# Running the attention and the softplus network side by side on one core: 256-token pairs in shared slots

## The chip, the cores and the metric

The kernel runs on one core of one Trainium2 chip. The metric is the device time of one execution in microseconds (us); "us" and "time" mean that everywhere below. The engines are named as in the profile: PE is TensorE (PEld its weight loads), DVE is VectorE, ACT is ScalarE, POOL is GpSimd, SP is SyncE, which here only issues transfers.

## What is computed

Three stages follow one another. A linear attention with a complex decay (2 sequences, 8 heads, 768 steps, head size 48) gives 1536 rows of 384 numbers. A network of width 2048 with a softplus is applied to each row, and then four networks ("experts") of width 1024 with a ReLU, weighted by given probabilities.

```python
def _attn_ref(q, k, v, a_re, a_im):                 # each (2, 8, 768, 48)
    mag = np.sqrt(a_re * a_re + a_im * a_im)
    scale = np.minimum(mag, 0.999) / (mag + 1e-06)
    a_re_n, a_im_n = (a_re * scale, a_im * scale)
    for t in range(S):
        ar, ai = (a_re_n[:, :, t, :, None], a_im_n[:, :, t, :, None])
        new_re = ar * S_re - ai * S_im
        new_im = ar * S_im + ai * S_re
        kv = np.einsum('bhd,bhe->bhde', k[:, :, t], v[:, :, t])
        S_re, S_im = (new_re + kv, new_im)
        y[:, :, t] = np.einsum('bhd,bhde->bhe', q[:, :, t], S_re)

def _moe_ref(x, w_in, w_out):                       # x (1536, 384), w_in (384, 2048)
    h = x @ w_in
    g = np.maximum(h, 0.0) + np.log1p(np.exp(-np.abs(h)))
    return g @ w_out

def _moe2_ref(x, domain_probs, w1, w2):             # w1 (4, 384, 1024)
    p = domain_probs / (domain_probs.sum(-1, keepdims=True) + 1e-09)
    for e in range(E):
        h = np.maximum(x @ w1[e], 0.0)
        out += p[:, e:e + 1] * (h @ w2[e])
```

## The kernel before

The work is done in three blocks, one behind the other, with a barrier between them.

**Attention.** The 1536 tokens are 12 chunks of 128 (six of each sequence). For each chunk the decays are turned into logarithms and angles (some 30 element-wise operations on 128x384 tiles on ACT, DVE and POOL), summed along time by a matmul with a triangular matrix, turned back by Exp and Sin, and multiplied into q and k. PE then transposes q and k (`L490`), forms the scores (`L508`), the output from the carried state (`L469`) and from the scores (`L474`), and the new state (`L480`). The function `pipeline` runs 15 periods in which five chunks are in different stages at once; a period's instructions stand in an order written by hand on each engine, tied by counting semaphores, and each engine executes its own in order. ACT needs two function tables and switches twice in a period (`L240`, `L271`).

**A check and a slow path** that runs only where a decay is too strong; with these inputs it is skipped.

**The networks.** `token_blocks` runs six weight stages (two halves of the softplus network, four experts), each over three blocks of 512 tokens, each over eight slices of 128 hidden columns. A tile is one slice for one block: `hidden` is nine matmuls (three parts of the row, each as high x low, low x high and high x high halves in fp32r) into one PSUM bank of 128x512, and nine more carry the activated tile into the three banks of `o_bank`, three tiles later (`LAG`). A softplus tile goes DVE `minus_abs` (`L833`), ACT `exp_of` (`L787`), ACT `log_of` (`L791`), DVE `add_relu` (`L839`), ACT `hi_of` (`L796`), DVE `lo_of` (`L845`). An expert tile needs ACT `L811` and DVE `L888` alone. There are 48 softplus tiles and 96 expert tiles. Weights come 256 KB at a time into `stg`, and POOL splits them into a high and a low half (`L137`, `L140`).

Of the kernel before, what the change touches and what calls it, by code (L numbers as in the profile page):

```python
# [24 lines left out]
LAG = 3  # L36
# [3 lines left out]

MAG_MAX = 0.999
MAG_EPS = 1e-6
# [5 lines left out]
PIECE = WCOLS // CHUNKS  # L48
PIECES = WCOLS // PIECE
NSTG = PIECES // NTB  # L50
FIRST, LAST = 32, 0

def build(nc, qn, kn, vn, ar, ai, consts, dp, weights, out):
    with ExitStack() as ctx:
# [3 lines left out]
        def sem(name):  # L59
            return ctx.enter_context(nc.semaphore(name))  # L60

        xh = sb("xh", [P, KC, TOK], F32R)
        xl = sb("xl", [P, KC, TOK], F32R)
        wh = [sb("wh0", [P, WCOLS], F32R)]
        wl = [sb("wl0", [P, WCOLS], F32R)]
        stg = sb("stg", [P, NSTG, PIECE])
        unit = sb("unit", [P, 1])
        sum_guard = sb("sum_guard", [P, 1])
        rs = sb("rs", [P, TOK])  # L70

        att = ExitStack()
        (t_q, t_k, t_v, t_ar, t_ai, t0, t1, t2, t3, t4, t_sin, t_cos) = [sb(n, [P, 2, DM], F32, att) for n in (
            "t_q", "t_k", "t_v", "t_ar", "t_ai", "t0", "t1", "t2", "t3", "t4", "t_sin", "t_cos")]
        qp = sb("qp", [P, H, 2, D], F32, att)
        kp = sb("kp", [P, 2, H, 2, D], F32, att)
# [3 lines left out]
        ys = sb("ys", [P, DM], F32, att)  # L81
        state = sb("state", [2 * D, DM], F32, att)
        rounded = sb("rounded", [P, DM], F32, att)
        cst = sb("cst", [P, 2 * P + CHUNKS + 4], F32, att)

        ends = sb("ends", [1, CHUNKS, DM], F32, att)
        least, any_strong = sb("least", [1, 1], F32, att), sb("any_strong", [1, 1], mybir.dt.int32, att)

        turned_k, at_step = sb("turned_k", [D, H, P], F32, att), sb("at_step", [D, 2 * P - 1], F32, att)  # L90
        pick, put = sb("pick", [P, D], F32, att), sb("put", [D, P], F32, att)
        att.close()
# [3 lines left out]

        wh.append(sb("wh1", [P, WCOLS], F32R))
        wl.append(sb("wl1", [P, WCOLS], F32R))
        NH = 4  # L100
        acc = sb("acc", [P, KC, TOK])
        gh = sb("gh", [P, NH, TB], F32R)
        gl = sb("gl", [P, NH, TB], F32R)
        sp = sb("sp", [P, 2, TB])
        gf = sb("gf", [P, 2, TB])
        dpe = sb("dpe", [P, TB])
        share = sb("share", [P, TB])
        ones = sb("ones", [P, 6])
        log_bias = ones[:, 0:1]
        yo = sb("yo", [P, KC, TB])  # L110

        loaded_c, state_zero, w_hi, w_used = sem("loaded_c"), sem("state_zero"), sem("w_hi"), sem("w_used")
        first_w = [sem(f"first_w{i}") for i in range(2)]
        loaded_w = [sem(f"loaded_w{i}") for i in range(NSTG)]

        def first_of(w):
            return w[:, 0:KC * FS].rearrange("p (k f) -> p k f", k=KC)

        def second_of(w):
            return w[:, KC * FS:WCOLS].rearrange("p (f d) -> p f d", f=NF)  # L120

        def heads(t, s):
            return t[:, s, :].rearrange("p (h d) -> p h d", d=D)

        def carry_row(dve, t, b, c, s, name):

            row = t[FIRST:FIRST + 1, s, :]
            if isinstance(c, int) and c == 0:
                dve.tensor_copy(row, row).then_inc(done[name], 1)
                return  # L130
            dve.scalar_tensor_tensor(row, b[LAST:LAST + 1, 0:DM], keep[FIRST:FIRST + 1, bass.ds(c, 1)], row,
                                     ALU.mult, ALU.add).then_inc(done[name], 1)

        def split_piece(pool, buf, i, slot, count):

            cs = bass.ds(i * PIECE, PIECE)
            pool.tensor_tensor(wh[buf][:, cs], stg[:, slot, :], unit[:].broadcast_to([P, PIECE]),  # L137
                               ALU.mult).then_inc(w_hi, 1)
            pool.wait_ge(w_hi, count + 2)
            pool.tensor_tensor(wl[buf][:, cs], stg[:, slot, :], wh[buf][:, cs].bitcast(F32),  # L140
                               ALU.subtract).then_inc(w_used, 1)

        decay_check = sem("decay_check")

        done = {n: sem(n) for n in (
            *[f"{n}{j}" for n in ("ld_ar", "ld_ai", "ld_q", "ld_k", "ld_v", "ends") for j in range(2)],
            "re2", "im2", "m2", "lnm2", "rmag", "clip", "lnclip", "lneps", "logr", "row_l", "sum_l", "exp_l", "exp_nl",
            "mag0", "magerr", "magfix", "mag", "absre", "den", "lnden", "rden0", "denerr", "rden", "tan", "neg",  # L150
            "atan", "signed", "theta", "row_p", "sum_p", "round", "frac", "abs", "sin", "cos", "q_e", "k_e",
            "q_re", "q_im", "k_re", "k_im", "tq0", "tk0", "tq1", "tk1", "qt0", "kt0", "qt1", "kt1", "a0", "a1",
            "am0", "am1", "y", "ys", "kv", "state", "kept", "yt", "xh", "xl")}

        def wait(eng, name, count):

            if not isinstance(count, int) or count > 0:
                eng.wait_ge(done[name], count)

        def landed(eng, name, c, s):  # L160

            eng.wait_ge(done[f"{name}{s}"], 8 * (c - s) + 16)

        def pipeline(eng, period):

            def stages_of(i):
                return i < CHUNKS - 1, i < CHUNKS, 1 <= i <= CHUNKS, 2 <= i <= CHUNKS + 1, i >= 3
            for i in range(4):
                period(i, i % 2, stages_of(i))
            with eng.Fori(2, CHUNKS // 2 - 1) as pair:  # L170
                for j in range(2):
                    period(pair * 2 + j, j, (True,) * 5)
            for i in range(CHUNKS - 2, CHUNKS + 3):
                period(i, i % 2, stages_of(i))

        with ExitStack() as ps:
            bank = [ps.enter_context(nc.psum_tensor(f"bank{i}", [P, 512], F32)) for i in range(8)]
            b_l, b_p, b_tr, b_y, b_st = bank[0], bank[1], bank[2:6], bank[6], bank[7]

            block = ps.enter_context(nc.Block())  # L180

            @block.sync
            def _(sy):
                def load(t, src, c, s, name):
                    sy.dma_start(t[:, s, :], src[bass.ds(c, 1), :, :]).then_inc(done[f"{name}{s}"], 16)

                def period(i, s, which):
                    squares, decays, phases, scores, outputs = which
                    if squares:
                        wait(sy, "neg", i)  # L190
                        load(t_ar, ar, i + 1, 1 - s, "ld_ar")
                        wait(sy, "tan", i)
                        load(t_ai, ai, i + 1, 1 - s, "ld_ai")
                    if decays:

                        if not isinstance(i, int) or i > 1:
                            sy.wait_ge(w_used, i - 1)
                        sy.dma_start(stg[:, s, :], weights[0, :, bass.ds(i * PIECE, PIECE)]
                                     ).then_inc(first_w[s], 16)
                    if phases:  # L200
                        wait(sy, "q_im", i - 2)
                        wait(sy, "q_re", i - 2)
                        load(t_q, qn, i - 1, 1 - s, "ld_q")
                        wait(sy, "k_im", i - 2)
                        load(t_k, kn, i - 1, 1 - s, "ld_k")
                    if phases:

                        wait(sy, "exp_l", i)
                        sy.dma_start(ends[:, bass.ds(i - 1, 1), :], t2[LAST:LAST + 1, 1 - s, :].unsqueeze(1)
                                     ).then_inc(done[f"ends{1 - s}"], 16)  # L210
                    if scores:
                        wait(sy, "kv", i - 3)
                        load(t_v, vn, i - 2, s, "ld_v")
# [804 lines left out]
```

## Time and profile before

| | |
|---|---|
| median of 3 runs (lowest, highest) | 846.11 us (845.89 to 848.02) |
| the profiled execution | 849.79 us, span 848.1 us |
| mean granted clock of PE in it | 0.924 |
| busy share: PE, PEld, DVE, ACT, POOL | 93%, 77%, 49%, 34%, 40% |
| chain that ended last | PE 70%, DVE 1% of the span |

The span is the time from the first to the last instruction; the execution is 1.7 us longer. The shares are means over blocks with different limits: the attention block ends at 243 us, the softplus tiles at 443 us, the expert tiles at 844 us. The granted clock is the share of full speed (2.4 GHz) that PE was allowed; its levels are 1.0 and 0.5.

### The profile page before, as it was taken

The numbers are of one execution on the slowest core, as the hardware profiler recorded it, in microseconds if no ns is written. First come the engines' busy times: TensorE is split into PE (matmuls) and PEld (weight loads), VectorE is DVE, ScalarE is ACT, GpSimd is POOL, SyncE is SP. The second block draws the span as 40 slices with busy tenths as digits, with TensorE's granted clock in tenths as the row PEclk, the third lists the DMA queues.
The fourth block names the chain that finished last, engine by engine and source line by source line (L and its number), as shares of the span: only waits on it lengthen the run. The fifth ranks groups of instructions, "written<-read, shape, count | busy, mean of one in ns | idle before, by whom it ended". The sixth has DMA issues, their size and how long they took to land.

```text
span 848.1 us, 10474 instructions
## 1 busy us (share of the span) xinstructions
PE 786.7 (93%) x3636; PEld 655.8 (77%) x3636; DVE 417.4 (49%) x624; ACT 290.7 (34%) x487; POOL 337.2 (40%) x275
## 2 busy tenths in 40 slices
PE   0489888899989999999999999999999999999998
PEld 0278778789968888788888888888888888888886
DVE  4989998988635757656553212122122122121222
ACT  5666655656334444345442111111111111111110
POOL 1665565445237173490005063361452442620210
PEclk9976775756769999999999999999999999999999
DMA  3222311230022211131001020120110201000111
GB/s 90 75 60 67 109 60 59 59 91 29 19 81 95 75 49 49 33 94 37 0 0 38 13 63 12 50 62 14 49 37 26 63 24 39 12 13 0 50 32 54
DMA packets 22627, 39.94 MB, mean 47 GB/s; under 512 B 2880, under 2 KB 10688, under 8 KB 22592
## 3 DMA queue, kind: packets, MB, share of 16 engines
q1 hardware_dynamic: 20768, 33.20, 13.0%
q0 software_dynamic: 1824, 6.29, 2.3%
q8 instruction: 20, 0.33, 0.2%
q14 instruction: 15, 0.12, 0.0%
HBM read 37.10 MB, written 2.36 MB: 47 GB/s over the span
## 4 chain that ended last, share of the span: by engine, by line
PE 70%; DVE 1%; issue 0%; DVEq 0%
PE h_bank L911 12%; PE h_bank L913 12%; PE h_bank L912 12%; PE o_bank L962 11%; PE o_bank L957 11%; PE o_bank L959 11%; PE o_bank L913 0%; PE o_bank L911 0%; PE o_bank L912 0%; DVE gl L845 0%; DVE acc L859 0%; DVE yo L903 0%; DVE acc L905 0%; DVE sp L833 0%; DVE gf L839 0%
## 5 line engine op out<-in xcount | busy, mean ns | idle before, releaser
L888 DVE SCALAR_TENSOR_TENSOR gl<-h_bank,gh 128x512 fp32r<-128x512 f32 x96 | 66.4, 692 | 294.8 <-ACT gh L811 294.8
L911 PE MATMUL h_bank<-xh,wl 128*128 (+1 forms) x432 | 171.8, 398 | 3.5 <-DVE ones L823 3.5
L811 ACT ACTIVATE gh<-h_bank 128x512 fp32r<-128x512 f32 x96 | 57.5, 599 | 337.0 <-PE h_bank L913 337.0
L913 PE MATMUL h_bank<-xh,wh 128*128 (+1 forms) x432 | 171.0, 396 | 0.0
L912 PE MATMUL h_bank<-xl,wh 128*128 (+1 forms) x432 | 170.2, 394 | 0.0
L957 PE MATMUL o_bank<-gh,wl 128*128 128x512 f32 x423 | 120.1, 392 | 0.0
L959 PE MATMUL o_bank<-gh,wh 128*128 128x512 f32 x423 | 120.1, 392 | 0.0
L962 PE MATMUL o_bank<-gl,wh 128*128 128x512 f32 x423 | 119.6, 391 | 0.2 <-DVE gl L845 0.2
L140 POOL TENSOR_TENSOR wl<-stg,wh 128x512 f32 (+1 forms) x72 | 96.6, 1341 | 9.6 <-POOL wh L137 7.6
L911 PEld LDWEIGHTS h_bank<-xh,wl 128*128 128x128 f32 x432 | 81.5, 189 | 22.4 <-issue 3.8
L913 PEld LDWEIGHTS h_bank<-xh,wh 128*128 128x128 f32 x432 | 81.5, 189 | 20.0
L137 POOL TENSOR_TENSOR wh<-stg,unit 128x512 f32 (+1 forms) x72 | 82.8, 1150 | 34.4 <-DMA stg<-weights 18.5
L912 PEld LDWEIGHTS h_bank<-xl,wh 128*128 128x128 f32 x432 | 81.6, 189 | 19.0
L957 PEld LDWEIGHTS o_bank<-gh,wl 128*128 128x128 f32 x423 | 79.3, 188 | 18.4
L959 PEld LDWEIGHTS o_bank<-gh,wh 128*128 128x128 f32 x423 | 79.5, 188 | 18.2
L962 PEld LDWEIGHTS o_bank<-gl,wh 128*128 128x128 f32 x423 | 79.4, 188 | 17.9 <-DVE gl L845 0.6
L744 POOL TENSOR_TENSOR acc<-yo,acc 128x1536 f32 (+1 forms) x8 | 28.1, 3513 | 141.7 <-DVE yo L863 141.7
L833 DVE TENSOR_SCALAR sp<-h_bank 128x512 uint32<-128x512 uint32 x48 | 33.0, 687 | 75.0 <-PE h_bank L913 75.0
L787 ACT ACTIVATE sp<-sp 128x512 f32<-128x512 f32 x48 | 30.4, 632 | 102.6 <-DVE sp L833 102.6
L759 POOL TENSOR_TENSOR share<-dpe,rs 128x512 f32<-128x512 f32 x12 | 15.5, 1290 | 103.6 <-DVE acc L861 69.8
L508 PEld LDWEIGHTS bank<-qt,kt 96*128 96x128 f32 x192 | 29.4, 240 | 20.4 <-issue 20.4
L508 PE MATMUL bank<-qt,kt 96*128 96x128 f32 x192 | 31.4, 332 | 14.3 <-DVE kt L409 14.3
(107 smaller groups left out, 1010.5 us busy)
## 6 DMA issues: line engine op xcount, KB each, us to landing
stg<-weights SPq DMA_DIRECT2D x72, 256.0 KB, 2.7
dpe<-dp POOLq DMA_DIRECT2D x15, 256.0 KB, 3.6
t_ar<-re_rows SPq DMA_DIRECT2D x12, 192.0 KB, 2.4
t_ai<-im_rows SPq DMA_DIRECT2D x12, 192.0 KB, 2.5
t_q<-q_rows SPq DMA_DIRECT2D x12, 192.0 KB, 3.6
t_k<-k_rows SPq DMA_DIRECT2D x12, 192.0 KB, 3.7
t_v<-v_rows SPq DMA_DIRECT2D x12, 192.0 KB, 2.6
yo<-dp POOLq DMA_DIRECT2D x3, 768.0 KB, 4.8
```

The costliest lines, as they stand in the source:

```text
L137: pool.tensor_tensor(wh[buf][:, cs], stg[:, slot, :], unit[:].broadcast_to([P, PIECE]), ALU.mult).then_inc(w_hi, 1)
L140: pool.tensor_tensor(wl[buf][:, cs], stg[:, slot, :], wh[buf][:, cs].bitcast(F32), ALU.subtract).then_inc(w_used, 1)
L508: mm = pe.matmul(b_tr[hh][:, h * P:(h + 1) * P], kt[:, 4 * hh + h, :], qt[:, 4 * hh + h, :], start=True, stop=True)
L811: act.activation(gh[:, f % NH, :], h_bank[f % NH][:], ACT.Relu).then_inc(g_hi, 1)
L833: dve.tensor_scalar(sp[:, f % 2, :].bitcast(U32), h_bank[f % NH][:].bitcast(U32), 0x80000000, None, ALU.bitwise_or).then_inc(e_in, 1)
L888: dve.scalar_tensor_tensor(gl[:, f % NH, :], h_bank[f % NH][:], 0.0, gh[:, f % NH, :].bitcast(F32), ALU.max, ALU.subtract).then_inc(g_read ...
L911: pe.matmul(dst, wt_l, in_h, start=start, stop=False)
L912: pe.matmul(dst, wt_h, in_l, start=False, stop=False)
L913: return pe.matmul(dst, wt_h, in_h, start=False, stop=stop)
L957: pe.matmul(o_bank[:, j, :], l2[:, f, j * P:(j + 1) * P], g_h, start=f == 0, stop=False)
L959: pe.matmul(o_bank[:, j, :], h2[:, f, j * P:(j + 1) * P], g_h, start=False, stop=False)
L962: mm = pe.matmul(o_bank[:, j, :], h2[:, f, j * P:(j + 1) * P], g_l, start=False, stop=f == NF - 1)
```

## The change

The barrier between attention and softplus network goes. The attention works on six pairs: a pair is the same 128-token chunk of both sequences, 256 tokens in all, and most element-wise operations of a pair are one instruction on 128x768. The softplus network works on the 256 tokens of a pair at a time: 16 tiles of 128x256 per pair, 96 in all, with both weight halves kept in SBUF (a ring of 16 pieces). All engines run one list of slots `g`. Slots -24 to -1 are a lead-in; slots 0 to 95 hold one softplus tile each; slots 96 to 191 one expert tile each. Pair p's attention is cut into 24 stages, stage s in slot 16p-24+s, so that in slots 0 to 79 the attention of later pairs stands in the same slots as the softplus tiles of earlier ones; stages 16 to 23 of one pair share slots with stages 0 to 7 of the next. Within a slot the order is fixed on each engine:

```python
# ACT                                             # DVE
for g in range(-LEAD, TILES):                     for g in range(-LEAD, TILES):
    if 0 < g <= S_TILES:                              if 0 < g <= S_TILES:
        hi_of(g - 1)                                      add_relu(g - 1)
    ...  # row halves for the experts                 ...  # row halves for the experts
    for p, s in stages_at(g):                         for p, s in stages_at(g):
        attention(p, s)                                   attention(p, s)
    for j in PIECES_AT.get(g, ()):                    if 0 <= g < S_TILES:
        hi_piece(j)                                       minus_abs(g)
    if 0 <= g < S_TILES:
        act.wait_ge(e_in, g + 1)          # from minus_abs(g)
        act.activation(sp..., ACT.Exp)
        act.wait_ge(e_exp, g + 1)
        act.activation(sp..., ACT.Ln, bias=one)   # add_relu(g) waits for it
# PE
for g in range(-LEAD, TILES):
    ahead = 0 < g < S_TILES and g % SF == LAG + 1
    if g >= 0 and not ahead:
        hidden(g)
    for p, s in stages_at(g):
        if s in (16, 20):
            y_turn(p, (s - 16) // 4)
        attention(p, s)
    if 0 <= g < S_TILES and g % SF == LAG:
        hidden(g + 1)
    if g >= LAG:
        outputs(g - LAG)
```

Other moves: `lo_of` of a softplus tile goes from DVE to POOL (256 columns); the high half of the weights from POOL to ACT (`hi_piece`, 128x768), the low half stays on POOL (`lo_piece`); a piece is 384 KB in two transfers. `NH` is 3 PSUM banks for `hidden` instead of 4. The stages, with their ACT and DVE work for a later pair (pair 0 does it in two halves of 384 up to stage 11):

```text
 s  ACT                                   DVE
 0  2 Square                              -
 1  Ln (m2)                               m2
 2  Exp, Ln                               halfmin, mag0, logr
 3  -                                     row_l, magerr, mag
 4  Abs                                   den
 5  Ln, Exp, then per chunk 2 Exp, 1 row  -
 6  -                                     denerr, rden, tan
 7  table, Arctan, table                  neg
 8  -                                     signed, theta, row_p
 9  -          (PE: 2 sums along time)    -
10  -                                     round, frac, round, frac
11  table, Abs, Sin, Sin, table           -
12, 15  -                                 2 products for q (chunk 0; 1)
13, 17  2 copies of turned q              2 copies of turned k
14, 18  -  (PE: scores)                   2 masked scores
15, 19  copy of y (PE: y, new state)      state
16, 20  xh (PE: y turned)                 xl
```

POOL has the bound and the product for k in stage 6, the product for q in 7 and the four products of the turned k in 12 and 13. PE turns q and k in stages 12 and 13 (16 and 17 for the second chunk). The probabilities of the experts are now normalised once on a 12-partition tile and read back through DRAM. The expert tiles, their order and their matmuls stay as they were.

## Rows read from the trace of the kernel before

**Rows 1.** Busy time, clock and DMA of the three blocks and the tail

```profile
0.00:243.10 243.10, 185.82 (x1044) 168.24 (x1045) 199.99 (x321) 138.58 (x244) 114.38 (x102) 0.74 0.21 63
243.10:443.40 200.30, 200.08 (x856) 162.21 (x857) 122.73 (x166) 93.84 (x148) 81.19 (x67) 0.99 0.17 54
443.40:844.00 400.60, 400.60 (x1737) 325.39 (x1735) 93.33 (x136) 58.26 (x96) 141.65 (x106) 1.00 0.11 33
844.00:848.10 4.10, 0.23 (x2) 0.00 (x0) 1.38 (x2) 0.00 (x0) 0.00 (x0) 1.00 0.34 128
```

**Rows 2.** Timeline of one softplus tile on DVE and ACT (start, length)

```profile
345.17 0.69 DVE L833 TENSOR_SCALAR sp<-h_bank 128x512 uint32<-128x512 uint32 x1 [2.31 <-PE h_bank L913]
...
345.78 0.68 DVE L839 SCALAR_TENSOR_TENSOR gf<-h_bank,sp 128x512 f32<-128x512 f32 x1
345.90 0.63 ACT L787 ACTIVATE sp<-sp 128x512 f32<-128x512 f32 x1 [2.30 <-DVE sp L833]
...
346.56 0.73 ACT L791 ACTIVATE sp<-sp,ones 128x512 f32<-128x512 f32 x1
...
347.19 0.60 ACT L796 CAST gh<-gf 128x512 fp32r<-128x512 f32 x1
```

**Rows 3.** Groups by line, attention block: DVE and one of POOL (busy, mean ns)

```profile
L409 DVE COPY kt<-bank 96x512 f32<-96x512 f32 x24 | 15.5, 677 | 1.9 <-PE bank L490 1.9
L375 DVE TENSOR_TENSOR qp<-t_q,t_cos 128x384 f32<-128x384 f32 x12 | 13.8, 1153 | 0.1
L311 POOL TENSOR_TENSOR kp<-t_k,t_sin 128x384 f32<-128x384 f32 x12 | 12.7, 1055 | 0.0
L432 DVE SCALAR_TENSOR_TENSOR t<-t 128x384 f32<-128x384 f32 x12 | 7.4, 614 | 0.4
L419 DVE TENSOR_SCALAR rounded<-bank 128x384 f32<-128x384 f32 x12 | 6.5, 545 | 1.1 <-PE bank L502 1.1
L360 DVE TENSOR_SCALAR t<-t 128x384 f32<-128x384 f32 x12 | 4.3, 360 | 0.7
```

**Rows 4.** Groups by line, attention block: ACT

```profile
L271 ACT ACT_TABLE_LOAD x13 | 16.7, 1283 | 0.2
L233 ACT COPY qt<-bank 96x512 f32<-96x512 f32 x24 | 13.8, 574 | 19.8 <-PE bank L490 19.8
L247 ACT ACTIVATE t<-t,cst 128x384 f32<-128x384 f32 x12 | 7.2, 600 | 0.0
L245 ACT ACTIVATE t<-t 128x384 f32<-128x384 f32 x12 | 6.3, 523 | 0.4
L254 ACT ACTIVATE t<-bank 128x384 f32<-128x384 f32 x12 | 5.6, 469 | 0.0
```

**Rows 5.** Timeline of PE in the attention block, both clock levels

```profile
46.82 3.65 PE L474 MATMUL bank<-t_v,am 128*128 128x48 f32 x16 [1.47 <-DVE am L440]
...
216.38 1.06 PE L490 MATMUL bank<-cst,kp 128*96 128x128 f32 x4
...
224.25 1.95 PE L474 MATMUL bank<-t_v,am 128*128 128x48 f32 x16
226.04 1.52 PE L480 MATMUL bank<-t_v,kp 128*96 128x48 f32 x16
227.41 0.62 PE L490 MATMUL bank<-cst,qp 128*96 128x128 f32 x4
...
229.50 1.95 PE L508 MATMUL bank<-qt,kt 96*128 96x128 f32 x16
231.29 1.88 PE L469 MATMUL bank<-state,qt 96*128 96x48 f32 x16
```

**Rows 6.** Timeline of PE, two matmuls of a 512-column tile

```profile
249.11 0.39 PE L912 MATMUL h_bank<-xl,wh 128*128 128x512 f32 x1
249.34 0.40 PE L913 MATMUL h_bank<-xh,wh 128*128 128x512 f32 x1
```

**Rows 7.** Timeline of the start: constants, POOL and DVE at once

```profile
6.04 1.28 ACT L240 ACT_TABLE_LOAD   x1 [1.63 <-DMA cst<-consts]
...
7.34 0.61 ACT L243 ACTIVATE t<-t,cst 128x384 f32<-128x384 f32 x1
...
9.61 1.05 POOL L137 TENSOR_TENSOR wh<-stg,unit 128x512 fp32r<-128x512 f32 x1
9.69 1.38 DVE L388 TENSOR_TENSOR t<-t 128x384 f32<-128x384 f32 x1 [2.63 <-POOL t L322]
```

More of the change, by code:

```diff
@@ L35 @@
 NE = 4
-LAG = 3
 NS1 = 2048 // FS
@@ L104, in build @@
[L104 to L132, printed above, removed]
@@ L147, in build @@
-        done = {n: sem(n) for n in (
[L148 to L153, printed above, removed]
+        ys = am[:, 0:KC, :].rearrange("p h t -> p (h t)")
@@ new lines, in build @@
+        s_o = ps.enter_context(nc.psum_tensor("s_o", [P, KC, TB], F32))
+        ps.close()
+        done = {n: sem(n) for n in (
+            *[f"{n}{j}" for n in ("ld_ar", "ld_ai", "ld_q", "ld_k", "ld_v") for j in range(2)],
+            "end_p", "end_l", "re2", "im2", "m2", "lnm2", "rmag", "lneps", "mag0", "halfmin", "logr", "row_l", "magerr",
+            "mag", "absre", "den", "lnden", "rden0", "sum_l", "exp_l", "exp_nl", "bound", "denerr", "rden", "tan", "k_e", "neg",
+            "atan", "q_e", "signed", "theta", "row_p", "sum_p", "round", "frac", "absf", "sin", "cos", "k_re", "k_im",
+            "q_re", "q_im", "tq0", "tk0", "tq1", "tk1", "qt0", "kt0", "qt1", "kt1", "a0", "a1", "am0", "am1", "y", "ys",
+            "kv", "state", "yt", "xh", "xl")}
@@ new lines, in before, with landed, heads, stages_at @@
+        def before(p):
+            return p + 1 if p else 0
+        def landed(eng, name, p, cs):
+            if p == 0 and cs.start == 1:
+                eng.wait_ge(done[f"{name}1"], 16)
+            else:
+                eng.wait_ge(done[f"{name}0"], 16 * (p + 1))
+        def heads(t, c):
+            return t[:, c, :].rearrange("p (h d) -> p h d", d=D)
+        def stages_at(g):
+            return [(p, g - (SF * p - LEAD)) for p in range(PAIRS) if 0 <= g - (SF * p - LEAD) < SPAN]
+        def first_of(w, j):
+            return w[:, j % RING, 0:KC * P].rearrange("p (k f) -> p k f", k=KC)
@@ new lines, in slow_act, with step @@
+        def slow_act(act):
+            act.wait_ge(stored, STORED)
+            act.preload_act_table_set("natural_log_exp_and_others")
+            with act.Fori(0, CHUNKS) as c:
+                act.wait_ge(g_vec, c * G_CHUNK + (G_START + 3))
+                act.activation(g_r, g_x, ACT.Ln, bias=ln_bias).then_inc(g_log, 1)
+                act.wait_ge(g_log, c + 1)
+                act.activation(g_r, g_r, ACT.Exp, scale=-0.5).then_inc(g_exp, 1)
+                def step(p, u):
+                    act.wait_ge(g_y, c * P + u + 1)
+                    act.copy(pick[:], ident[:, bass.ds(p, 1)].broadcast_to([P, D])).then_inc(g_pick, 1)
+                    act.copy(put[:], at_step[:, bass.ds(p * -1 + (P - 1), P)]).then_inc(g_put, 1)
+                time_steps(act, step)
+            for tb in range(NTB):
+                for i in range(SF):
+                    act.wait_ge(s_in, tb * SF + (i + 1))
+                    act.activation(s_sp[:], s_sp[:], ACT.Exp).then_inc(s_exp, 1)
+                    act.wait_ge(s_exp, tb * SF + (i + 1))
+                    act.activation(s_sp[:], s_sp[:], ACT.Ln, bias=one).then_inc(s_log, 1)
```

1639 lines of the change are left out of this document (894 added, 745 removed).

## The prediction

> **What bounds the kernel now.** First the windows by block [rows 1]: attention 243.1 us, softplus tiles 200.3, expert tiles 400.6, tail 4.1. In the last two blocks PE is busy for the whole window at full clock: 48 tiles in 200.3 us and 96 in 400.6 are 4.17 us each, 18 matmuls of 0.23 us [rows 6]. In the attention block DVE is busy for 200.0 of 243.1 us, and PE for 185.8, but at a mean granted clock of 0.74. The chain of waits runs on PE from 243 us to the end; in front of it DVE sets the pace, 16.7 us per chunk (200.0 / 12). So the change is aimed at a real gap: per pair of chunks DVE sets some 33 us, then PE sets another 33 (200.3 / 6), and neither needs the other's engine much. The second reading is the timeline of one softplus tile [rows 2]: of its 4.17 us ACT waits 2.30 and DVE 2.31, so the string of four operations between them costs nothing now. After the change it is what I look at first.
>
> **The fixed string in a slot.** On each engine the slot's attention stands between two links of one string: DVE add_relu(g-1), [attention], minus_abs(g), then ACT Exp(g), Ln(g), then add_relu(g) on DVE. ACT in turn does hi_of(g-1), [attention], Exp(g). Both engines run in order, so no attention work can slide past, and a slot costs the string plus what the slot's attention adds on the slower side. Sizes at 256 columns: DVE from PSUM takes 0.545 at 384 [rows 3] and 0.69 at 512 [rows 2], 1.1 ns a column, so 0.41; ACT takes 0.523 at 384 [rows 4] and 0.63 at 512 [rows 2], 0.85 ns a column, so 0.41, and 0.51 for the Ln with its bias. The second DVE operation starts 0.08 before the first ends, a hand-over takes 0.04 [rows 2]. The string: 0.33 + 0.41 + 0.04 + 0.41 + 0.04 + 0.51 + 0.04 = 1.8 us. With ACT's side (add_relu 0.41, hi_of 0.39, then Exp and Ln, hand-overs) it is the same 1.8.
>
> **PE in a slot.** A weight load with its matmul comes every 0.112 us where few columns move (16 in 1.95 less the last one's tail [rows 5]), and every 0.231 with 512 columns [rows 6]. 256 columns lie between; alone they are 256 / 2.4 GHz = 0.107, next to the lower row. I take 0.115, 2.07 us a tile; the bounds are 2.0 and 4.17. Attention adds per chunk, at full clock [rows 5]: turning 16 x 0.11 = 1.8, scores 1.8, state 1.75, scores x v 1.8, new state 1.4, two sums 1.3, y 0.3, so 10.2, and 20.4 a pair. PE alone would need 16 x 2.07 + 20.4 = 53.5 us per 16 slots.
>
> **What attention adds, slot by slot.** A 768-wide DVE operation from SBUF is 0.614 [rows 3] plus 384 x 1.1 ns, about 1.0 as a link of a chain, 0.9 without dependence; ACT 0.523 + 0.33 = 0.85, 0.75 when the next overlaps, 0.93 with a bias; a table load 1.28 [rows 4].
> Stages 8 to 15 (no other pair beside): signed, theta, row_p 3.0; sums 0.2; round and frac 4 x 0.55 = 2.2; stage 11: two table loads, Abs, Sin, Sin 5.1, and 0.75 for the copy of the rows for the experts, 5.9; then stages 12 to 15, where each waits for PE, which has its own tile's 18 matmuls in between. There PE alone needs 4 x 2.07 + 8.4 = 16.7, and with the waits (q turned only after POOL's 2 products of 1.06 [rows 3], the state behind all of y) I get 3.5 + 6.2 + 3.8 + 6.9 = 20.4. Sum with four strings: 7.2 + 11.3 + 20.4 = 38.9; at least 35.2.
> Stages 16 to 23 beside 0 to 7 of the next pair: xh and two Squares 1.9; copies of q and k, m2, Ln 3.6; Exp, halfmin, mag0, logr (masking beside) 3.6; state, row_l, magerr, mag 4.9; xh, Abs, den 2.6; Ln, Exp, four Exp from PSUM at 0.47 [rows 4] less overlap and two rows 3.9; denerr, rden, tan 3.0; two table loads and Arctan 3.5. That is 27.0, without the waits for PE 24.4; with eight strings 41.4, at least 38.8.
> So 16 slots take some 80 us where PE needs 53.5 and the kernel before 66.7 (33.4 + 33.3). The string, 16 x 1.8 = 29, is paid in series with the attention; before, it lay under PE.
>
> **The sum.** Slots 0 to 79 hold the first group five times and the second four: 5 x 38.9 + 4 x 41.4 = 360 less 0.7 (no copy in the first); the eight slots with stages 16 to 23 alone 22; slots 80 to 95 without attention 16 x 2.07 + 0.5 for each of six weight pieces on ACT, 37. That is 419.
> Two additions. POOL and DVE hold each other up where DVE reads two SBUF operands: DVE's 384-wide product took 1.38 instead of 0.56 while POOL ran [rows 7], and L375 has a mean of 1.153 [rows 3]. POOL now has a lo_of in every slot; I add 0.8 for each of some five slots per pair with several such DVE operations: 20 us; bounds 0 and 45. PE has gaps of some 3 us in stages 5 to 8 and 11; in the attention block of before, with gaps too, the mean clock was 0.74 [rows 1], and at the low level 16 matmuls took 3.65 instead of 1.95 [rows 5]. That hurts only stages 12 to 19, where PE is waited for; half clock all through would cost 18 us a pair. I take 2, so 10; bounds 0 and 90. Softplus with attention: 449 us; the bounds are 385 (5 x 35.2 + 4 x 38.8 + 20 + 34) and 554 (419 + 45 + 90).
> Lead-in: pair 0 runs with nothing to cover it. The constants are now the fifth transfer instead of the third; ACT started at 6.04 [rows 7], now about 7. Stages 1 to 11 in halves of 384, by the same rows, with three weight copies on ACT, come to 27 us; stages 12 to 15 of the first chunk (products 2.2, turning 2 to 3.5, copies 0.6, scores 2, mask 1.3, y and state 3.3 to 5) 13; the last eight lead-in slots hold the second group without the string, 27. Sum 74, bounds 64 and 85 (ten weight pieces, loaded through two buffers, fall in the last ten slots too).
> Experts: the same 96 tiles, PE-bound with ACT and DVE far from it [rows 1]: 400.6. Tail 4.1, and 1.2 for twelve transfers in place of three: 5.3.
> Span 74 + 449 + 400.6 + 5.3 = 929, against 848.1, and 930.7 with the 1.7 around it, against 849.8. The profiled execution is 3.7 above the median of the runs, so 927 on the scale of 846.11: 9.6% slower.
>
> What I cost at nothing: lo_of on POOL (0.8 a slot, POOL 40% busy now), the weight splits during the expert tiles (ACT has over 340 us free there [rows 1]), the probabilities through DRAM (needed only when the first expert block ends, some 33 us after slot 96).
>
> **A rule of the skill against a row.** ACT switches tables four times a pair. A load takes 1.283 [rows 4], and the next operation begins 0.02 behind it, 7.34 after 6.04 + 1.28 [rows 7]; so I paid 1.3 each. The Trainium skill ("ScalarE: Activation LUTs", What ACT_TABLE_LOAD costs) puts a drain of about 1.38 us beside each load. Were that so here, 20 switches in slots 0 to 95 would add, as an estimate from that page, 28 us, and the time would be 955. The row shows no such gap.
>
> **The rivals.**
> *PE-bound, faster.* If the string and the attention overlap after all, PE sets slots 0 to 95: 96 x 2.07 + 5 x 20.4 = 301; with 70 of lead-in the span is 777, the time 775. For it speaks that no engine is full by count (DVE, the busiest beside PE, had 16.7 us a chunk in the attention block [rows 1]). Against it, that they have it in series. It decides from this point: lead-in and slots together must stay under 443.4, so with 74 of lead-in, 80 slots with attention must average below (369 - 37) / 80 = 4.2 us; I get 4.8 without additions.
> *Everything at its low bound, near break-even.* No collisions, no waits for PE: 64 + 385 + 406 = 855 span, time 853.
> *The clock falls.* Half clock in most of stages 12 to 19: about 60 more than forecast, 987. The clock row of before (0.74) speaks for it, the denser matmuls against it. The Trainium skill ("TensorE: Matmul & The Clock Gate", HAM oscillation) says that a matmul stream broken by waits is throttled again at each pause; the 0.74 agrees.
> *Narrow matmuls as dear as wide ones* (0.231): PE needs 96 x 4.17 + 102 = 502, time about 980. The 0.112 row speaks against it.
>
> **How the numbers follow.** Within 0.3% is what a measurement of this kernel can tell from no change. The forecast (span sums from 880 to 960) 0.50, the low bound 0.13, the clock 0.13, wide price 0.04, the PE-bound case 0.17 (775 to 843), and 0.03 for a result within 0.3%, out of the lower cases. So faster 0.17, same 0.03, slower 0.80. The range runs from 850, which takes in the low bound, to 1000, which takes in the clock case and leaves out the faster one and little above. The forecast's own range is 880 to 960.
>
> **What would show it.** In the changed profile the expert tiles should start near 523 us. In slots 0 to 79 Exp should wait for minus_abs in each slot, PE should wait for DVE, ACT and POOL (busy below 75% of these windows at full clock), and a slot should take near 5 us; slots 80 to 95 near 2.1. Matmuls of 256 columns should follow each other at 0.11 to 0.125. The lead-in should end between 64 and 85. I am wrong if the slots with attention average below 4.2 us, or if the chain of waits stays on PE's matmuls from slot 0 on.

## The result and the profile after

The changed kernel takes 925.73 us (923.21 to 926.30, median of 4 runs) against 846.0 beside it: 1.0932 times as long, interval 1.0905 to 1.0959. Forecast were 927 and 850 to 1000.

The windows of the changed kernel by block (start and end, length, busy time with instruction counts of PE, PEld, DVE, ACT, POOL, then granted clock, DMA share, GB/s): lead-in, slots 0 to 71, slots 72 to 79, slots 80 to 95, expert tiles, tail. Slots end with add_relu; slot 0 is taken to begin 5.1 us, a slot of stage 8, ahead of its own at 82.41.

```profile
0.00:77.30 77.30, 31.89 (x164) 24.17 (x164) 45.23 (x59) 45.98 (x73) 39.98 (x29) 0.88 0.44 132
77.30:458.20 380.90, 280.67 (x2020) 266.30 (x2021) 174.95 (x305) 189.80 (x349) 110.71 (x108) 0.83 0.08 24
458.20:483.90 25.70, 25.31 (x217) 25.05 (x216) 9.86 (x23) 12.82 (x29) 5.87 (x8) 1.00 0.01 2
483.90:519.90 36.00, 35.14 (x289) 34.78 (x288) 13.33 (x33) 25.40 (x55) 22.65 (x22) 1.00 0.18 56
519.90:919.50 399.60, 394.26 (x1752) 326.72 (x1750) 95.14 (x143) 77.24 (x124) 76.54 (x35) 1.00 0.13 39
919.50:923.80 4.30, 0.00 (x0) 0.00 (x0) 0.00 (x0) 0.00 (x0) 0.00 (x0) 0.50 0.09 26
```

Attention and softplus tiles, 443.4 us one behind the other [rows 1], take 519.9 side by side; the experts take what they took. In the second row no engine is full: PE 74%, DVE 46%, ACT 50%.

The groups by line of slots 0 to 79 (count, busy and mean, then idle time of the engine just before them and what ended it):

```profile
L711 ACT ACTIVATE sp<-sp,cst 128x256 f32<-128x256 f32 x80 | 40.7, 508 | 2.6
...
L844 DVE SCALAR_TENSOR_TENSOR sp<-h_bank,sp 128x256 f32<-128x256 f32 x80 | 34.0, 424 | 137.3 <-ACT sp L711 137.3
L709 ACT ACTIVATE sp<-sp 128x256 f32<-128x256 f32 x80 | 33.2, 416 | 107.8 <-DVE sp L839 107.5
L839 DVE TENSOR_SCALAR sp<-h_bank 128x256 uint32<-128x256 uint32 x80 | 33.2, 415 | 1.2 <-PE h_bank L1029 1.0
```

On the mean DVE waits for the Ln 1.7 us a slot (137.3 / 80) and ACT for minus_abs 1.3 (107.5 / 80); minus_abs itself hardly waits for PE (1.0 us in all). Before, DVE's wait for PE, and ACT's wait for DVE behind it, covered this string [rows 2]. The timeline of one slot (start, length; here the slot of stage 12), and three tile matmuls further on:

```profile
268.58 0.41 DVE L839 TENSOR_SCALAR sp<-h_bank 128x256 uint32<-128x256 uint32 x1
269.03 0.42 ACT L709 ACTIVATE sp<-sp 128x256 f32<-128x256 f32 x1 [0.86 <-DVE sp L839]
...
269.48 0.51 ACT L711 ACTIVATE sp<-sp,cst 128x256 f32<-128x256 f32 x1
270.01 0.42 DVE L844 SCALAR_TENSOR_TENSOR sp<-h_bank,sp 128x256 f32<-128x256 f32 x1 [1.02 <-ACT sp L711]
...
274.54 0.28 PE L1027 MATMUL h_bank<-xh,wl 128*128 128x256 f32 x1
274.65 0.28 PE L1028 MATMUL h_bank<-xl,wh 128*128 128x256 f32 x1
274.77 0.28 PE L1029 MATMUL h_bank<-xh,wh 128*128 128x256 f32 x1
```

From minus_abs to add_relu 1.43 us, and 0.35 from add_relu to the next minus_abs (253.77 to 254.12 in the slot of stage 9): 1.78. Matmuls of 256 columns follow each other at 0.12.

A slot is taken from one add_relu to the next. All 16 slots of the third period (slots 32 to 47), then six of them: stages 9, 10, 11, 12, 13, and the one of stage 19 with stage 3 of the next pair.

```profile
248.63:333.58 84.95, 63.58 (x462) 60.46 (x462) 39.51 (x68) 42.94 (x79) 23.13 (x23) 0.84 0.09 24
...
253.77:255.55 1.78, 1.78 (x6) 1.15 (x5) 0.76 (x2) 1.25 (x3) 0.73 (x1) 0.50 0.15 53
...
255.55:259.72 4.17, 4.17 (x31) 4.17 (x31) 2.89 (x6) 1.33 (x3) 0.74 (x1) 0.83 0.01 1
259.72:267.30 7.58, 3.08 (x24) 2.67 (x22) 1.72 (x3) 7.00 (x9) 0.74 (x1) 1.00 0.00 0
267.30:270.01 2.71, 0.00 (x0) 0.00 (x0) 1.69 (x4) 1.33 (x3) 1.77 (x2) 0.50 0.00 0
270.01:278.72 8.71, 7.46 (x53) 7.42 (x54) 2.13 (x5) 2.50 (x5) 3.74 (x5) 0.77 0.16 47
...
303.93:312.15 8.22, 8.22 (x50) 8.22 (x50) 4.18 (x7) 1.81 (x4) 0.73 (x1) 0.58 0.18 48
```

A slot with next to no attention is the string, 1.78. A period is 84.95 us; before, two chunks and their softplus tiles took 66.7.

### The profile page after: what moved, and what is told of

It is laid out like the page before. It is cut to its first block, busy times and chain, and to the rows that moved or that the text cites. A ratio compares the mean times of both kernels' runs of the same rounds, so it can differ in the third digit from the quotient of the medians.

```text
span 923.8 us, 11143 instructions
## 1 busy us (share of the span) xinstructions
PE 767.3 (83%) x4436; PEld 677.0 (73%) x4436; DVE 338.5 (37%) x560; ACT 351.2 (38%) x629; POOL 255.8 (28%) x201
## 4 chain that ended last, share of the span: by engine, by line
PE 67%; ACT 14%; DVE 10%; issue 7%; DMA 1%; POOL 1%; SPq 0%; DVEq 0%; ACTq 0%; POOLq 0%
PE h_bank L1027 9%; PE h_bank L1028 9%; PE h_bank L1029 9%; PE x_bank L1061 7%; PE x_bank L1055 7%; PE x_bank L1052 7%; DVE t L719 3%; ACT sp L711 2%; PE o_s L1052 2%; PE x_bank L1001 2%; PE o_s L1055 2%; PE o_s L1061 2%; PE x_bank L946 2%; PE x_bank L966 2%; ACT sp L709 2%
## 5 line engine op out<-in xcount | busy, mean ns | idle before, releaser
L1027 PE MATMUL h_bank<-xh,wl 128*128 128x256 f32 (+1 forms) x576 | 200.5, 348 | 24.3 <-DVE sp L844 23.3
L1028 PE MATMUL h_bank<-xl,wh 128*128 128x256 f32 (+1 forms) x576 | 198.6, 345 | 0.0
L1029 PE MATMUL h_bank<-xh,wh 128*128 128x256 f32 (+1 forms) x576 | 198.2, 344 | 0.0
L888 DVE SCALAR_TENSOR_TENSOR gel<-h_bank,geh 128x512 fp32r<-128x512 f32 x96 | 66.3, 691 | 286.7 <-ACT geh L702 286.7
L556 POOL TENSOR_TENSOR gl<-sp,gh 128x256 fp32r<-128x256 f32 x96 | 76.1, 793 | 303.9 <-ACT gh L688 303.9
L1027 PEld LDWEIGHTS h_bank<-xh,wl 128*128 128x128 f32 x576 | 114.6, 199 | 38.9 <-issue 14.6
L551 POOL TENSOR_TENSOR wl<-stg,wh 128x768 fp32r<-128x768 f32 x48 | 89.6, 1869 | 173.2 <-ACT wh L676 173.2
L1061 PE MATMUL x_bank<-gel,wh 128*128 128x512 f32 x279 | 78.4, 389 | 0.0
L1052 PE MATMUL x_bank<-geh,wl 128*128 128x512 f32 x279 | 78.4, 389 | 0.0
L1055 PE MATMUL x_bank<-geh,wh 128*128 128x512 f32 x279 | 78.4, 389 | 0.0
L1052 PE MATMUL o_s<-gh,wl 128*128 128x256 f32 x288 | 62.9, 331 | 4.5 <-DVE xl L879 4.5
```

Source lines behind the costliest of these rows:

```text
L551: pool.tensor_tensor(wl[:, j % RING, :], stg[:, j % 2, :], wh[:, j % RING, :].bitcast(F32), ALU.subtract).then_inc(w_lo, 1)
L556: pool.tensor_tensor(gl[:, g % NG, :], sp[:, g % NH, :], gh[:, g % NG, :].bitcast(F32), ALU.subtract).then_inc(g_lo, 1)
L888: dve.scalar_tensor_tensor(gel[:, g % NG, :], h_bank[g % NH][:], 0.0, geh[:, g % NG, :].bitcast(F32), ALU.max, ALU.subtract).then_inc(ge_l ...
L1027: pe.matmul(dst, w_l[:, k, :], xh[:, k, cols], start=k == 0, stop=False)
L1028: pe.matmul(dst, w_h[:, k, :], xl[:, k, cols], start=False, stop=False)
L1029: mm = pe.matmul(dst, w_h[:, k, :], xh[:, k, cols], start=False, stop=k == KC - 1)
```

## The experiments

All expectations name times of the whole kernel. "Period" is the same 16 slots in each kernel's trace. The kernel before, timed beside each group of experiments, had medians of 842.5 to 845.4 us (846.0 beside the changed kernel), so a difference of a few us between two experiments is read from the slots rather than from the times.

**1. The string first in the slot.** DVE does minus_abs(g), and ACT Exp and Ln of tile g, ahead of the slot's attention; nothing is left out.

```diff
 # DVE                                 # ACT
+minus_abs(g)                         +Exp(g), Ln(g)
 attention(p, s)                       attention(p, s)
-minus_abs(g)                         -Exp(g), Ln(g)
```

> Only the order within a slot is changed: DVE does minus_abs(g) right behind add_relu(g-1), ACT does Exp(g) and Ln(g) right behind hi_of(g-1), and the slot's attention comes after them on both. Theory (string and attention are paid in series, 1.78 us in each of 80 slots): the string then runs beside the other engine's attention; the slots without a wait for PE lose about 1 us each where DVE works and 0.6 where ACT works, so the 80 slots fall from 406 us to about 345 to 365 and the time to 865 to 885. Rival (PE, with its waits and its half clock, sets the slots): less than 15 us is gained, time above 910. The low clock must not come more often for that, since PE gets denser.

Measured 918.13 (916.47 to 919.29), in the rival's branch: my theory of what would undo the loss falls. A row of that kernel's waits by line (us in all, times, longest), and its period:

```profile
DVE sp L839 <- PE h_bank L1029: 92.4, 55, 7.3
```

```profile
238.48:319.25 80.77, 60.28 (x463) 57.05 (x462) 39.83 (x68) 41.88 (x80) 22.44 (x24) 0.89 0.09 25
```

minus_abs now waits 92.4 us for PE in 55 waits (the longest 7.3). It comes early on DVE, but hidden(g) still stands in PE's order behind the attention and the outputs of the slot before. What the slots of stages 5 (6.15 to 1.77), 7 and 11 give up, those of stages 8 (5.14 to 7.52), 12 and 13 take back. So a second theory, tried in experiments 5 and 6: string and PE's order hold each other, and both must move.

**2. The string without Ln.** Left out is the Ln, so the softplus is not computed.

```diff
-  act.activation(sp..., ACT.Exp).then_inc(e_exp, 1)
-  act.wait_ge(e_exp, g + 1)
-  act.activation(sp..., ACT.Ln, bias=one).then_inc(e_log, 1)
+  act.activation(sp..., ACT.Exp).then_inc(e_log, 1)
```

> The Ln of every softplus tile is left out (one ACT operation of 0.51 us and a hand-over of 0.04 in the string of each slot); everything else stays. Theory of the series: each of some 55 slots in which PE isn't waited for gets 0.5 us shorter, the others less, so 25 to 45 us go: 880 to 900. The 16 slots without attention gain nothing, as PE sets them at 2.1. Rival (PE sets the slots): the time stays above 915.

Measured 900.43 (899.20 to 903.96); the period of slots 32 to 47:

```profile
240.12:319.40 79.28, 61.29 (x462) 58.17 (x462) 40.06 (x69) 34.88 (x63) 23.08 (x23) 0.87 0.09 26
```

The time is 0.4 above the range. The slot of stage 9 falls from 1.78 to 1.24, that of stage 11 from 7.58 to 7.04, of stage 12 from 2.71 to 2.17: 0.54 each, the Ln and its hand-over. Slots that PE ends (stage 14, 3.94; stage 15, 6.88) stay. The period loses 5.7, not 16 x 0.54 = 8.6.

**3. Two thirds of the tile's matmuls.** Left out are low x high in `hidden` and high x high in `outputs`, 6 of 18 matmuls of each softplus tile.

```diff
-  pe.matmul(dst, w_h[:, k, :], xl[:, k, cols], ...)
+  if g >= S_TILES:
+      pe.matmul(dst, w_h[:, k, :], xl[:, k, cols], ...)
-  for i in range(KC):                       # w_h x g_h
+  for i in range(KC if g >= S_TILES else 0):
```

> Each softplus tile has 12 matmuls instead of 18: the product of the low half of the activations in the hidden layer and the product of the high halves in the output are left out. PE's work falls by 0.7 us in each of 96 slots. Theory of the series: only the slots in which PE is waited for (stages 12 to 15, 17 and 19, and the last 16) gain, 15 to 35 us in all: 890 to 910. Rival (PE sets the slots): all gain, 66 us or more: 860 or less.

Measured 902.13 (900.66 to 903.68), as the string theory has it. The slots that only add string and element-wise work stay (stage 8 at 5.15, stage 11 at 7.58); slots behind PE get shorter (stage 14 from 3.94 to 3.22, that of stage 19 with stage 3 from 8.22 to 6.86). The last 16 slots lose only 1.0 in all, as most of them then take the bare string (1.78) or the string with a weight piece (2.49).

**4. The low half of a tile on 16 columns.** Left out are 240 of 256 columns of `lo_of` on POOL after the first tiles.

```diff
-  pool.tensor_tensor(gl[:, g % NG, :], sp[:, g % NH, :], ...)
+  n = PT if g < NG else 16
+  pool.tensor_tensor(gl[:, g % NG, 0:n], sp[:, g % NH, 0:n], ...)
```

> POOL's lo_of of a softplus tile works on 16 columns instead of 256 after the first four tiles, so the low halves are stale: POOL's 0.8 us beside DVE in each slot all but goes. The forecast gave such collisions 20 us: if that is right, 905 to 912. If the collisions are smaller than forecast, as the slot of stage 4 (4.41 us, the undisturbed sum) suggests, 916 to 923. Should POOL's lo_of hold up more than DVE, as through PE's wait for the low half, below 900.

Measured 919.99 (918.42 to 924.64): the second branch. The slot of stage 8 falls from 5.14 to 4.75 and that of stage 6 of the next pair from 5.55 to 5.13, 0.8 a period, some 4 us in all. The difference of the times is 5.7 (925.73 - 919.99), but against the kernel before the two can't be told apart (1.0962, interval 1.0847 to 1.1076, against 1.0932). Either way POOL's operation in every slot costs far less than the 20 that I added for collisions.

**5. PE one tile ahead, alone.**

```diff
-  if g >= 0 and not ahead:
-      hidden(g)
+  if -1 <= g < TILES - 1:
+      hidden(g + 1)
```

> The order of the changed kernel, with TensorE alone issuing hidden(g+1) at the start of slot g. In the changed kernel the second half of a turn stands behind hidden(g) in the slots of stages 13 and 17. If that queue is part of why those slots took 8.2 to 8.7 us against 6.2 and 6.7 forecast, each loses 0.5 to 1.5 us and the kernel 5 to 15 us: 910 to 920 us. If the strings in the slots alone set the time, TensorE's order does nothing: 923 to 927 us.

Measured 924.40 (923.15 to 925.96), no change, the second branch: where the string ends the slot, an earlier tile is worth nothing. The slot of stage 13 stays long too, at 8.9 to 10.0.

**6. String first and PE one tile ahead:** the edits of 1 and 5 together.

> The string heads the slot, as in the first experiment (minus_abs ahead of the attention of the slot on VectorE, Exp and Ln ahead of it on ScalarE), and TensorE issues hidden(g+1) at the start of slot g, one slot early. If what held the first experiment was TensorE's order (hidden(g) queued behind the attention and the outputs of slot g-1: VectorE's minus_abs waited 92 us for it in all), that wait falls below 30 us, the slots of stages 1, 4, 5, 7 and 11 show the shared string again, and the time is 875 to 900 us. If the attention pair's own chain of waits is what fills the slots, the time stays over 908 us, because a gain in one slot reappears as a wait in the next.

Measured 885.63 (883.95 to 889.12), 1.0488 of before (1.0437 to 1.0540). Its waits and its period:

```profile
DVE sp L839 <- PE h_bank L1029: 5.6, 17, 0.6
```

```profile
231.38:305.93 74.55, 59.94 (x465) 56.68 (x464) 40.03 (x68) 41.90 (x80) 22.68 (x24) 0.93 0.09 28
```

The wait falls from 92.4 to 5.6. Alone, the two edits are worth 8 and 1 us; together 40. For this order of the string the second theory holds, and the slots of stages 5 and 7 are the bare 1.78.

**7. Attention alone.** Left out are minus_abs, Exp, Ln, all but 16 columns of add_relu and of both halves, and 13 of the 18 matmuls of a tile.

> The string is left out: no minus_abs, Exp or Ln, VectorE takes max of 16 columns for each softplus tile instead, hi and lo copy 16 columns, and TensorE does 5 of the 18 matmuls of a tile; the softplus experts are not computed. What is left is attention in the slots of the changed kernel. If the slots are attention plus a string of 1.8 us in series, 80 slots lose most of 1.8 us each where no TensorE wait takes it, and the last 16 fall from 2.2 to under 1.2 us: 740 to 775 us, with the slots of a pair summing to 51 to 60 us against 85. If the attention pair alone is a chain that long, the time stays over 800 us.

Measured 776.9 (773.7 to 778.53). The period, and the last 16 slots:

```profile
188.65:247.86 59.21, 41.97 (x255) 38.69 (x255) 28.96 (x54) 25.11 (x48) 15.28 (x24) 0.70 0.12 34
349.80:369.16 19.36, 13.29 (x84) 11.97 (x82) 3.56 (x18) 7.98 (x23) 12.12 (x22) 0.83 0.26 82
```

The period is in the range, the time 2 us above it: attention alone takes 59.2 of the 84.95 us, and the difference, 25.7, is 1.6 a slot (the matmuls left out are in it; experiment 9 parts them). The last 16 slots take 1.2 each, and the expert tiles run as before. PE had a lower clock here (0.70 against 0.84 in the period), so attention alone is rather long in this run: its turns take 6.6 us of the period's chain of waits against 3.6 in the changed kernel.

**8. The string over two slots, two ways.** In the first, minus_abs(g) heads slot g, Exp and Ln end it, add_relu(g) ends slot g+1, the halves follow at the head of slot g+2, and PE issues hidden one tile ahead. In the second, minus_abs(g) ends slot g, Exp and Ln head slot g+1, add_relu(g) ends it, and PE keeps the order of the change.

```diff
 # DVE, first way                      # DVE, second way
-add_relu(g - 1)                      -add_relu(g - 1)
+minus_abs(g)                          attention(p, s)
 attention(p, s)                       minus_abs(g)
-minus_abs(g)                         +add_relu(g - 1)
+add_relu(g - 1)
```

> The string is spread over two slots and TensorE runs ahead: minus_abs(g) heads slot g on VectorE (hidden(g) was issued in slot g-1), Exp and Ln stand at the end of slot g on ScalarE, add_relu(g) at the end of slot g+1 on VectorE, hi and lo of the tile at the head of slot g+2. No link waits in its own slot, so what is left of the 1.78 us is 0.7 us or less of VectorE's and 0.8 of ScalarE's own time, where these engines set the slot at all. If the serial string is the price of the change, a pair falls from the 75 us of the run with string first and TensorE ahead to 60 to 66 us (58 is what attention alone took) and the kernel to 810 to 850 us. If the slots of attention are as long as they are for TensorE's work and the clock, it stays near 880.

> The other way to spread it, with TensorE's order as in the changed kernel: minus_abs(g) at the end of slot g on VectorE, Exp and Ln at the head of slot g+1 on ScalarE, add_relu(g) at the end of slot g+1. If only the links' being in one slot cost the time, this is as good as the run above, within 10 us, in 815 to 855. If TensorE's order matters as it did with the string first (918 against 886 us), it stays 20 us or more behind.

Measured 930.32 (928.98 to 931.34) and 888.73 (885.88 to 893.03). Both miss. The first way's waits of PE and a PE row of its timeline, then the second way's waits of minus_abs for PE and its period:

```profile
PE h_bank L1031 <- DVE sp L848: 46.8, 26, 4.8
```

```profile
302.45 0.38 PE L1031 MATMUL h_bank<-xh,wl 128*128 128x256 f32 x1 [2.25 <-DVE sp L848]
```

```profile
DVE sp L843 <- PE h_bank L1033: 25.6, 21, 1.8
```

```profile
230.62:305.40 74.78, 59.45 (x463) 56.51 (x462) 39.68 (x69) 41.51 (x79) 22.83 (x23) 0.92 0.10 28
```

With NH = 3 banks, hidden(g+1) needs the bank that add_relu(g-2) read, and this now stands at the end of DVE's slot g-1: PE, one tile ahead, waits 46.8 us there with its attention behind it. I had counted only the links of the string, not the release of the bank. The two ways differ in PE's order and in where DVE's and ACT's parts stand, so this run shows the wait, but not that it is all of the 42 us between them. The second way comes to the period of experiment 6 by another road (74.78 against 74.55): PE's order is that of the change, but minus_abs(g) stays at the end of its slot, behind hidden(g), and waits 25.6 us for PE where it waited 92.4 in experiment 1. So PE's order need not move if the string moves another way.

**9. What the other 15.6 us of that period are** (74.78 - 59.21): the second way of 8 with 5 of 18 matmuls of a tile, the same five as in 7.

> The kernel with the string over two slots (888.7 us; 75 us for a pair), with 5 of the 18 matmuls of each softplus tile: the softplus result is wrong by what is left out, VectorE's, ScalarE's and POOL's work is unchanged. It asks what the 17 us are that a pair takes there beyond attention alone (58 us). If they are the softplus work of VectorE and ScalarE that stands in their order between attention's links, only little of it goes: the last 16 slots lose 10 us and a pair 5 to 10, so 830 to 855 us. If they are TensorE's 13 matmuls (25 us a pair), the pair falls to 62 or less and the time to 812 or less.

Measured 835.58 (834.60 to 836.61), in the first branch. Period and last 16 slots:

```profile
216.86:285.06 68.20, 42.84 (x255) 36.69 (x255) 39.63 (x68) 41.21 (x79) 22.73 (x23) 0.73 0.10 30
402.06:432.81 30.75, 21.37 (x81) 18.11 (x81) 13.16 (x33) 24.12 (x55) 21.80 (x22) 0.52 0.21 64
```

Of 15.6 us, 6.6 go with 13 matmuls a tile (about 25 us of PE); 9.0 stay, with the softplus work of DVE, ACT and POOL between the attention's links. How the three share it is not shown; in this period 9.9 us of the chain of waits stand on POOL. The last 16 slots lose 4.2 (34.99 to 30.75), not the 10 that I expected.

**10. Filler for the clock, twice.** In the slots of the changed kernel PE's first turn (line 1001) runs at half clock. Timeline, with the slot's later steps:

```profile
270.15 1.00 POOL L546 TENSOR_TENSOR kp<-b_k,t 128x384 f32<-128x384 f32 x1
...
271.25 1.06 PE L1001 MATMUL x_bank<-cst,qp 128*96 128x128 f32 x4 [7.59 <-issue]
...
272.11 1.06 PE L1001 MATMUL x_bank<-cst,kp 128*96 128x128 f32 x4
...
275.60 0.60 PE L1001 MATMUL x_bank<-cst,qp 128*96 128x128 f32 x4
...
276.68 0.69 DVE L812 COPY kt<-x_bank 96x512 f32<-96x512 f32 x1 [2.79 <-PE x_bank L1001]
...
277.28 0.41 DVE L839 TENSOR_SCALAR sp<-h_bank 128x256 uint32<-128x256 uint32 x1
```

PE has stood for 7.59 us; the turn waited for POOL's product, which ends at 271.15; outputs(g-3) and hidden(g) stand between the two turns, and minus_abs behind the copy of the second. Filler matmuls (their result is never read) went into the idle time, first in seven stages:

```diff
+  if s in (8, 10, 11, 12, 16, 17, 18):     # behind the attention of the stage
+      for _ in range(12 if s != 12 else 6):
+          pe.matmul(h_bank[(g + 1) % NH][:, 0:PT], ...)
```

> The changed kernel with filler matmuls (256 columns each, 12 at the end of the attention of stages 8, 10, 11, 16, 17 and 18 and 6 of stage 12; their result is never read) in TensorE's idle time before the turns. The clock that the chip grants in the stretch beside attention was 0.83 on the mean and 0.50 in the slot of stage 8. If the half clock is what TensorE's waits in the turns cost, the granted clock in that stretch rises over 0.93 and the time falls by 5 to 15 us, to 910 to 920 us. If half clock is hidden by the strings, the time does not move (922 to 928), and if the filler itself stands in the way of the turns it rises over 930.

Measured 943.24 (942.17 to 944.31), the third branch. Its turn, and its slots of stages 12 and 13:

```profile
276.67 1.06 PE L1001 MATMUL x_bank<-cst,qp 128*96 128x128 f32 x4 [7.58 <-issue]
```

```profile
272.73:275.44 2.71, 0.00 (x0) 0.00 (x0) 1.69 (x4) 1.33 (x3) 1.77 (x2) 0.67 0.00 0
275.44:285.29 9.85, 8.62 (x59) 8.58 (x60) 2.13 (x4) 2.50 (x5) 3.73 (x5) 0.74 0.15 43
```

The clock over the whole span rose from 0.916 to 0.937, and in slots 0 to 71 from 0.83 to 0.88 (over 0.93 was expected), but PE was idle again ahead of the turn, which stayed at 1.06, and six fillers stood behind it. The slot of stage 19 with stage 3 grew too, from 8.22 to 10.1. So this run says nothing of the clock's price. The second time, 44 fillers right ahead of the first turn:

```diff
+  if g >= 2 and s == 12:                   # ahead of the turn
+      for _ in range(44):
+          pe.matmul(h_bank[(g + 1) % NH][:, 0:PT], ...)
```

> The changed kernel with 44 filler matmuls of 256 columns (result never read) right ahead of the first turn, in the slot of stage 12, where TensorE has nothing to do for some 7 us before POOL's k product lets the turn start. The earlier filler ended too soon (TensorE idle 3.6 us of the slot of stage 11 and all of the slot of stage 12 after it, the turn's four transposes still 1.06 us) and a part of it stood behind the turn in TensorE's order. If the half clock in the turn costs what its rows say (transposes 1.06 against 0.60, the outputs behind them 1.9 against 1.2), the slot of stage 13 falls from 8.7 to 7.2 to 7.7 us in five pairs and the kernel by 5 to 8 us, to 918 to 921. If the half clock is hidden there, the slot stays at 8.7 and the time at 924 to 927.

Measured 921.75 (918.36 to 924.54). The turn of the third of the five pairs and the tile behind it, then the same turn in the first of them:

```profile
266.65 0.61 PE L1001 MATMUL x_bank<-cst,qp 128*96 128x128 f32 x4 [2.31 <-issue]
267.10 0.60 PE L1001 MATMUL x_bank<-cst,kp 128*96 128x128 f32 x4
...
269.11 0.41 PE L1027 MATMUL h_bank<-xh,wl 128*128 128x256 f32 x1
```

```profile
99.48 1.06 PE L1001 MATMUL x_bank<-cst,qp 128*96 128x128 f32 x4 [4.22 <-issue]
```

In four of five pairs the turn runs at 2.4 GHz; the fillers end some 2.3 us ahead of it. The slot of stage 13 falls to 7.4 in three of them. In the pair shown it takes 8.9:

```profile
182.64:190.04 7.40, 6.16 (x53) 6.19 (x54) 2.13 (x5) 2.49 (x5) 3.78 (x5) 1.00 0.17 53
265.42:274.32 8.90, 7.67 (x53) 7.69 (x54) 2.13 (x4) 2.49 (x5) 3.76 (x5) 0.81 0.14 46
```

Here the level falls some 1.3 us after the turn's start, in PE's unbroken work (granted 1.00 from 266.65 to 267.90, then 0.51 to 271.00; the matmuls of the tile are 0.21 apart). In the first of the five pairs (9.5) the fillers ended 4.22 us ahead of the turn, and the turn itself ran at 1.06. The half clock there costs 1.4 us or more a pair where it is avoided (8.8 to 9.9 without filler, 7.4 with), and the kernel gains some 4, between the two branches: 1.0915 of before (1.0867 to 1.0962) against 1.0932 (1.0905 to 1.0959) without filler. The gain in the slot is shown, that of the whole time is inside these intervals.

## Why the prediction was right, step by step

| step | forecast | measured |
|---|---|---|
| string in a slot | 1.8 | 1.78 (timeline); its Ln is worth 0.54 in a slot that PE does not end |
| 256-column matmul, tile | 0.115, 2.07 | 0.12, 2.16 |
| lead-in | 74 (64 to 85) | 77.3 |
| slots 0 to 79 | 449 - 37 = 412, 5.15 each | 406.6, 5.08 each |
| slots 80 to 95 | 37 | 36.0 |
| expert tiles begin at | 523 | 519.9 |
| expert tiles and tail | 400.6 + 5.3 | 399.6 + 4.3 |
| span | 929 | 923.8 |

**The string in series.** This step carried the forecast and it held: slots with next to no attention take the bare 1.78, without the Ln 10 of the 16 slots of a period are shorter by its whole 0.54 (experiment 2), and experiment 7 without the string gives 59.2 a period, with it 84.95. Not all of it is paid in series: 16 x 1.78 would be 28.5, and the difference is 25.7. Exp waited for minus_abs in 53 of the 96 slots, not in each as the prediction had it. The sum of the two groups of stages, 38.9 + 41.4 = 80.3, is 4.7 short of the period.

A slip in the sum: 16 x 2.07 and six times 0.5 are 36.1, not 37, for slots 80 to 95; 36.0 was measured.

**The two additions were mis-sized the other way.** Collisions of POOL and DVE, 20, are some 4 to 6 as far as POOL's new operation goes (experiment 4). The waits for PE, 10 for half clock and what the stages held, are more: the slot of stage 13 takes 8.7 against 6.2 and that of stage 19 with stage 3 takes 8.2 against 6.7, four a period, some 20 in all. Of the first, 1.4 or more is half clock where experiment 10 avoids it. I had seen that q's turn waits for POOL's products, but not that POOL does lo_of ahead of them, nor that minus_abs stands behind the copy of the second turn. The part of lo_of is small: on 16 columns (experiment 4) the slot of stage 13 still takes 8.1 to 9.3. Together the additions came to 25 us (406.6 less 360 - 0.7 + 22) where I had 30, so the errors cancel. That 925.73 lies so near 927 is luck; the terms were not that good.

**PE.** Only in the last slots is it the bound by itself; in the others it is waited for at links of the attention, and a third of the tile's matmuls less gave 24 us. In the period of slots 32 to 47 the chain of waits stands on PE for 36 of 85 us, on ACT for 26 and on DVE for 14, the rest being issue. The PE-bound rival was to hold if slots averaged below 4.2 us; they average 5.08, and 4.66 in experiment 6, the best order tried (74.55 / 16). Only where work is left out do they come to it (3.7 in 7), and there the time falls below that of before.

**What I had not seen** is what the loss hangs on: I put it to the two engines on either side of attention. Moving the string away from the attention on both of them gave 8 us. PE's order is the third side: with the tile issued a slot ahead as well, it gave 40; the second way of experiment 8, which leaves minus_abs behind its tile, gave 37 with PE's order as it was. Then the softplus work of DVE, ACT and POOL that stays between the attention's links costs 9 us a period, and attention in its fixed slots alone 59, where DVE needed 33 for two chunks before. The forecast had 80.3 - 16 x 1.8 = 51.5 for attention without its strings. Why it takes that long in slots was not taken apart by an experiment; in experiment 7 the chain of its period stands on PE for 32 of 59 us, at a mean clock of 0.70. No order that does all the work came under 846.

**The table loads.** The forecast paid 1.28 each, no drain. The changed kernel's timeline of ACT around the sines:

```profile
261.31 1.28 ACT L585 ACT_TABLE_LOAD   x1
...
262.60 0.85 ACT L646 ACTIVATE t<-t 128x768 f32<-128x768 f32 x1
...
265.02 1.28 ACT L582 ACT_TABLE_LOAD   x1
266.31 0.42 ACT L709 ACTIVATE sp<-sp 128x256 f32<-128x256 f32 x1
```

The operation behind each load starts 0.01 after its end, the one ahead of the second load ends at 265.00, 0.02 before it, and the slot of stage 11 with both takes 7.58 against 7.7 forecast. The drain of about 1.38 us that the Trainium skill names ("ScalarE: Activation LUTs", What ACT_TABLE_LOAD costs) does not show here; the measurement decides. Slots 0 to 95 hold 18 such loads, not the prediction's 20: two of pair 1 (at 74.34 and 76.49) fall in the lead-in.

## What to carry to other kernels

Before two blocks with different limits are run side by side in fixed slots, count the string of dependent operations that each slot holds from end to end: busy shares of 46 to 74% said that there was room, and 80 strings of 1.78 us beside the attention's own chain took it. Where engines run in order, moving a link of such a string forward pays only where its input comes forward too: string first and PE ahead gave 8 and 1 us alone and 40 together. Spreading the string over two slots gave 37 without moving PE, because its first link stayed behind the matmuls it waits for. A step issued ahead needs its buffer's release to be early as well. Filler against half clock helped only shortly ahead of the work: the turn ran at full clock where fillers ended 2.3 us before it, and at half clock where they ended 4.2 or 7.6 us before it.

## What the runs showed of the hardware

**The clock fell while PE worked.** In the slot of stage 19 it came to 0.58 on the mean with PE busy for all 8.22 us. Its timeline at the fall:

```profile
302.83 1.95 PE L966 MATMUL x_bank<-b_v,am 128*128 128x48 f32 x16
...
304.62 2.61 PE L972 MATMUL x_bank<-b_v,kp 128*96 128x48 f32 x16
```

The same 16 matmuls of 48 columns took 1.52 us at full clock [rows 5]; PE came from some 3.5 us of such narrow ones, without a gap. A PE that is never idle is not one that keeps its clock. In experiment 9 the last 16 slots ran at 0.52 with PE busy for 21.4 of 30.75 us.

**One row costs as much as 128.** Adding a row on one partition in the changed kernel, and a sum of the same width on all 128:

```profile
251.35 0.95 DVE L786 TENSOR_TENSOR t<-t,row_p 1x768 f32<-1x768 f32 x1
...
295.84 0.94 DVE L725 TENSOR_TENSOR t<-t 128x768 f32<-128x768 f32 x1
```
